# Turning the MLP's first rows inside the last expert's chunk, a new order of the first step, and block ends joined by two engines

**Profile.** One profiled execution on the slowest core, in us unless ns is written; L12 is line 12 of the kernel. 1 busy time (PEld: TensorE's weight loads), 2 busy tenths in 40 slices (PEclk: granted clock), 3 DMA queues, 4 the chain that ended last, 5 costly groups with the idle time before them and its releaser, 6 DMA issues.

```text
span 516.0 us, 9941 instructions
## 1 busy us (share of the span) xinstructions
PE 499.5 (97%) x3540; PEld 427.3 (83%) x3541; DVE 352.9 (68%) x832; ACT 308.2 (60%) x647; POOL 87.5 (17%) x139
## 2 busy tenths in 40 slices
PE   8999999999999999999999999999999999999995
PEld 3777777757999999998788888988988988989894
DVE  6788888858551555586577888686666578666656
ACT  4788777712341444475666776765666665656663
POOL 7000000002111111139602222007000001200001
PEclk9999999999999999999999999999999999999998
DMA  8399788731695699999610000004000000200002
GB/s 219 103 327 324 261 287 276 280 124 42 231 340 206 192 370 350 386 352 352 205 36 1 0 2 1 1 1 144 20 1 2 0 2 0 83 1 1 1 1 81
DMA packets 41268, 72.33 MB, mean 140 GB/s; under 512 B 4036, under 2 KB 11460, under 8 KB 41220
## 3 DMA queue, kind: packets, MB, share of 16 engines
q1 hardware_dynamic: 36402, 61.61, 34.7%
q0 software_dynamic: 2320, 7.60, 4.6%
q10 hardware_dynamic: 2498, 2.51, 1.4%
HBM read 57.56 MB, written 14.16 MB: 139 GB/s over the span
## 4 chain that ended last, share of the span: by engine, by line
PE 81%; DVE 8%; ACT 6%; issue 3%; DMA 1%; DVEq 0%; POOLq 0%; POOL 0%; ACTq 0%
PE ps_sum L2090 17%; PE ps_h L2001 12%; PE ps_y L1745 10%; PE ps_g L2071 7%; PE ps_g L2072 7%; PE ps_g L2078 7%; PE ps_qk L1766 4%; PE ps_turn L1796 4%; PE ps_pv L1828 4%; PE ps_pv L1809 2%; DVE acts L1613 1%; PE ps_pv L1842 1%; ACT acts L1116 1%; ACT below_zero L1120 1%; DVE acts L1598 1%
## 5 line engine op out<-in xcount | busy, mean ns | idle before, releaser
L1135 ACT ACTIVATE a_hi<-acts 128x512 fp32r<-128x512 f32 (+1 forms) x72 | 50.0, 702 | 54.2 <-DVE acts L1604 32.3
L2071 PE MATMUL ps_g<-x_hi,in_hi 128*128 128x512 f32 x184 | 73.3, 399 | 2.0 <-ACT x_hi L1098 0.9
L2072 PE MATMUL ps_g<-x_hi,in_lo 128*128 128x512 f32 x184 | 72.5, 394 | 0.0
L1617 DVE TENSOR_TENSOR a_lo<-acts,a_hi 128x512 fp32r<-128x512 f32 (+1 forms) x72 | 57.6, 802 | 20.1 <-ACT a_hi L1135 19.4
L1598 DVE SCALAR_TENSOR_TENSOR acts<-below_zero,acts 128x512 f32<-128x512 f32 x48 | 34.1, 711 | 51.0 <-ACT below_zero L1120 50.8
L2001 PEld LDWEIGHTS ps_h<-xg_t,up_w 128*128 128x128 f32 x576 | 65.6, 192 | 0.9 <-ACT xg_t L1059 0.2
L2001 PE MATMUL ps_h<-xg_t,up_w 128*128 128x128 f32 x576 | 65.9, 275 | 0.0
L977 ACT ACTIVATE prob<-prob,low 128x288 f32<-128x288 f32 (+1 forms) x96 | 48.2, 504 | 19.9 <-DVE low L1265 19.8
L2090 PE MATMUL ps_sum<-t_hi,a_hi 128*128 128x256 f32 x192 | 54.7, 285 | 3.5 <-DVE a_lo L1617 1.8
L2090 PE MATMUL ps_sum<-t_hi,a_lo 128*128 128x256 f32 x192 | 54.1, 282 | 0.0
L2090 PE MATMUL ps_sum<-t_lo,a_hi 128*128 128x256 f32 x192 | 54.1, 282 | 0.0
(11 more groups left out here) (231 smaller groups left out, 1094.2 us busy)
## 6 DMA issues: line engine op xcount, KB each, us to landing
raw<-in_moe_w SPq DMA_DIRECT2D x16, 1024.0 KB, 7.0
up_w<-in_moe_w SPq DMA_DIRECT2D x16, 1024.0 KB, 9.8
in_raw<-in_moe_w_in SPq DMA_DIRECT2D x4, 1024.0 KB, 9.0
out_t<-in_moe_w_out SPq DMA_DIRECT2D x4, 1024.0 KB, 10.7
rows<-zeros SPq DMA_DIRECT2D x2, 1792.0 KB, 11.5
v_pair<-in_v SPq DMA_DIRECT2D x8, 384.0 KB, 5.9
rows<-x_tok SPq DMA_DIRECT2D x6, 512.0 KB, 7.1
k_pair<-in_k SPq DMA_DIRECT2D x7, 432.0 KB, 4.6
```

Of the source, the lines that this page charges most:

```text
L1135: act.activation(a_hi[:, TO[part], :], acts[:, FROM[part], :], ACT.Copy).then_inc(a_hi_done[part], 1)
L1617: dve.tensor_tensor(a_lo[:, TO[part], :], acts[:, FROM[part], :], a_hi[:, TO[part], :], ALU.subtract).then_inc(a_lo_done[part], 1)
L2071: pe.matmul(to, high[:, c, :], x_hi[:, c, :], start=(c == 0), stop=False)
L2072: pe.matmul(to, low[:, c, :], x_hi[:, c, :], start=False, stop=False)
```

**Timings so far.**

| what | us |
|---|---|
| median of three runs | 517.78 (517.71 to 519.55) |
| profiled execution, its own time | 517.8 |
| its span in the trace | 516.0 |
| PE busy in the span | 499.5 (97%) |
| DVE / ACT / POOL busy | 352.9 / 308.2 / 87.5 |
| last expert's down products start, MLP's first up product starts | 236.46, 244.47 |
| the first up product's wait for the low parts of the rows | 0.39 |
| a load of a quarter of the input weights (1 MB), issue to landing, median | 9.0 |

**Reference program.**

```python
attn_out = softmax(scale * q @ k.T, kept: 4 sink columns and a window of 128) @ v     # 2 x 8 heads x 768 x 64
x = attn_out.transpose(0, 2, 1, 3).reshape(1536, 512)
# expert layer: 8 experts, 512 -> 1024 -> 512
do_compute = x @ w_skip > 0
e_idx = argmax(xc @ w_gate); gate_w = softmax(xc @ w_gate)[e_idx]
out[do_compute] = xc + gate_w * (relu(xc @ w1[e]) @ w2[e])      # other rows stay x
# MLP on all rows, 512 -> 2048 -> 512
h = x @ w_in
g = where(h > 0, h, exp(min(h, 0)) - 1)
return g @ w_out
```

**Patch.** The last chunk of the last expert is taken out of the loops on TensorE, ScalarE and VectorE (a register names it). In it TensorE turns the row tiles 1 to 3 between the two halves of the down products, ScalarE makes their high parts and VectorE their low parts there, before the chunk's result is copied; the splits of input weight pairs 2 and 3 go behind them. SyncE waits for the last of the gathers before the loads of the second quarter of the input weights and the third of the output weights, no longer behind them. The terms of step 0 are split ahead of the steps; in step 0 ScalarE clears the second half before it rounds the first. At a block's end ScalarE copies P7 and P1 out of PSUM, VectorE does five joins where it did seven, and GpSimd two; the joins stand at other places of the steps. At the very end the copies of P2 and P6 become one copy of P2, and the joins and stores are regrouped. The tile x_keep moves from under x_lo, and the tile there under row_sb.

```diff
@@ -785,11 +801,11 @@
             sp.wait_ge(lo_b, NPX)
             load_out(1)
 
+            sp.wait_ge(gathered[TB - 1], 16)
             sp.wait_ge(down_done, base_of(sp, E - 1) + 1)
             load_in(1)
             load_out(2)
 
-            sp.wait_ge(gathered[TB - 1], 16)
             sp.wait_ge(up_done, base_of(sp, E) * 2)
...
-            for event, count, first, cols in ((last_step, 3, 2, right), (last_pooled, 1, 0, right), (last_pooled, 2, 2, left),
-                                              (last_step, 6, 0, left)):
+            for event, count, first, cols in ((last_pooled, 1, 0, right), (last_step, 3, 0, left), (last_pooled, 2, 2, right),
+                                              (last_step, 4, 2, left)):
...
             for p in range(FP // 2, FP):
                 sum_terms(p)
+            def join_two_one(tb):
+                pool.wait_ge(out_step, 5 * tb + 3)
+                pool.tensor_tensor(row_sb[:, 2:4, right], row_sb[:, 2:4, right], p_one[:], ALU.add).then_inc(joined, 1)
+
+            def join_two_two(tb):
+                pool.wait_ge(p_seven_kept, tb + 1)
+                if tb:
+                    for i in range(2, TB):
+                        pool.wait_ge(out_stored[i], 16 * tb)
+                pool.wait_ge(out_step, 5 * tb + 4)
+                pool.tensor_tensor(row_sb[:, 2:4, left], row_sb[:, 0:2, left], u_three[:], ALU.add).then_inc(joined, 1)
...
-            for i in range(TB):
+            for i in range(2):
                 pool.wait_ge(out_stored[i], 16 * (NB - 1))
-            pool.wait_ge(sides_kept, 1)
+            pool.wait_ge(side_kept, 1)
             pool.tensor_tensor(row_sb[:, 0:2, right], p_one[:], side_two, ALU.add).then_inc(last_pooled, 1)
-            pool.wait_ge(last_step, 4)
-            pool.tensor_tensor(row_sb[:, 2:4, left], u_three[:], sum_two, ALU.add).then_inc(last_pooled, 1)
+            pool.wait_ge(out_step, 5 * (NB - 1) + 1)
+            pool.wait_ge(last_step, 1)
+            pool.tensor_tensor(row_sb[:, 2:4, right], row_sb[:, 2:4, right], sum_one, ALU.add).then_inc(last_pooled, 1)
...
-                turn_in(g + 1)
-                hook(2)
-                hook(3)
+                if not last:
+                    turn_in(g + 1)
+                    hook(2)
+                    hook(3)
+
+            def first_rows(i, end):
+                if i:
+                    act.wait_ge(x2_turned, i)
+                else:
+                    act.wait_ge(xg_turned, end + 1)
+                act.activation(x_hi[:, :, i * P:(i + 1) * P], ps_x2[i][:], ACT.Copy).then_inc(x2_hi_done, 1)
...
+            final = final_of(act, bases[0], lambda g: chunk(g, lambda j: None))
+            chunk(final, lambda j: split_in_expert(E - 1, j, None, None, lambda p: in_hi_pair(act, p),
+                                                   lambda p: out_hi_pair(act, p)), last=True)
+            for i in range(TB):
+                first_rows(i, end)
+            for p in (2, 3):
+                in_hi_pair(act, p)
...
-            def keep_p_one(tb):
-
-                act.wait_ge(early_done, (tb + 1) * FP)
+            def keep_first_two(tb):
+
+                act.wait_ge(first_summed, tb + 1)
                 if tb:
-                    act.wait_ge(out_step, 7 * tb)
+                    act.wait_ge(out_step, 5 * tb)
+                    act.wait_ge(joined, 2 * tb)
+                act.activation(u_three[:], ps_sum[P7][:], ACT.Copy).then_inc(p_seven_kept, 1)
                 act.activation(p_one[:], ps_sum[P1][:], ACT.Copy).then_inc(p_one_kept, 1)
...
+                if s == 0:
+
+                    clear(s, 1)
+                    high(s, 0)
+                    exponential(s, 1)
+                    high(s, 1)
+                    return
+                if deferred(s - 1):
                     high(s - 1, 2)
-                    high_terms(s - 1, 1)
-                if not after_start(s):
-                    high(s, 0)
+                    if s > 1:
+                        high_terms(s - 1, 1)
+                if starts_block(s):
+                    keep_first_two(tb - 1)
+                high(s, 0)
                 high_terms(s, 0)
-                if starts_block(s):
-                    keep_p_one(tb - 1)
                 if s in LATE:
                     what, n = LATE[s]
                     (in_hi_pair if what == "in" else out_hi_pair)(act, n)
@@ -1180,8 +1231,6 @@
                 if ends_block(s):
                     next_rows()
                 exponential(s, 1)
-                if after_start(s):
...
-            def keep_sides():
-
-                for n, (side, product) in enumerate(((side_two, P2), (side_six, P6))):
-                    act.wait_ge(block_summed, 3 * (NB - 1) + n + 1)
-                    act.activation(side, ps_sum[product][:], ACT.Copy).then_inc(sides_kept, 1)
-
-            for i in range(TB):
-                first_rows(i)
+            high_terms(0, 0)
+            high_terms(0, 1)
             act.wait_ge(y_copied, end + 1)
             store_rows(end - 1)
             for s in range(STEPS):
                 superstep(s)
-            keep_p_one(NB - 1)
-            keep_sides()
+            keep_first_two(NB - 1)
+            act.wait_ge(block_summed, 3 * (NB - 1) + 1)
+            act.activation(side_two, ps_sum[P2][:], ACT.Copy).then_inc(side_kept, 1)
...
+            def beside_last(j):
+                split_in_expert(E - 1, j, None, None, lambda p: in_lo_pair(dve, p), lambda p: out_lo_pair(dve, p))
+                if j == NP:
+                    first_rows()
...
+            final = final_of(dve, bases[0], lambda g: chunk(g, lambda j: None))
+            chunk(final, beside_last)
+            for p in (2, 3):
+                in_lo_pair(dve, p)
...
+            def join(tb, step, to, a, product):
+
+                if step > 2:
+                    dve.wait_ge(out_step, 5 * tb + step - 1)
                 dve.tensor_tensor(to, a, ps_sum[product][:], ALU.add).then_inc(out_step, 1)
+
+            def sum_four(tb):
+                dve.wait_ge(p_seven_kept, tb + 1)
+                dve.wait_ge(early_done, (tb + 1) * FP)
+                if tb:
+                    dve.wait_ge(out_stored[2], 16 * tb)
+                    dve.wait_ge(out_stored[3], 16 * tb)
+                join(tb, 1, row_sb[:, 2:4, right], u_three[:], P4)
 
             def c_one_one(tb):
                 dve.wait_ge(p_one_kept, tb + 1)
+                dve.wait_ge(block_summed, 3 * tb + 1)
                 if tb:
                     dve.wait_ge(out_stored[0], 16 * tb)
                     dve.wait_ge(out_stored[1], 16 * tb)
-                joined(tb, 1, row_sb[:, 0:2, right], p_one[:], P2, 1)
+                join(tb, 2, row_sb[:, 0:2, right], p_one[:], P2)
 
             def u_two(tb):
-                joined(tb, 2, p_one[:], p_one[:], P6, 2)
-
-            def u_three_sum(tb):
-                joined(tb, 3, u_three[:], p_one[:], P7, 0)
-
-            def c_two_one(tb):
-                if tb:
-                    dve.wait_ge(out_stored[2], 16 * tb)
-                    dve.wait_ge(out_stored[3], 16 * tb)
-                joined(tb, 4, row_sb[:, 2:4, right], u_three[:], P4, 0)
+                dve.wait_ge(block_summed, 3 * tb + 2)
+                join(tb, 3, p_one[:], p_one[:], P6)
 
             def u_four(tb):
-                joined(tb, 5, p_one[:], p_one[:], P5, 3)
-
-            def c_two_two(tb):
-                joined(tb, 6, row_sb[:, 2:4, left], u_three[:], P5, 0)
+                dve.wait_ge(block_summed, 3 * tb + 3)
+                join(tb, 4, row_sb[:, 0:2, left], p_one[:], P5)
 
             def c_one_two(tb):
-                joined(tb, 7, row_sb[:, 0:2, left], p_one[:], P3, 0)
+                dve.wait_ge(late_done, (tb + 1) * FP)
+                dve.wait_ge(joined, 2 * tb + 2)
+                join(tb, 5, row_sb[:, 0:2, left], row_sb[:, 0:2, left], P3)
...
+                sum_four(last)
                 dve.wait_ge(p_one_kept, NB)
-                step(1, u_three[:], p_one[:], ps_sum[P7][:])
-                step(2, sum_one, u_three[:], ps_sum[P4][:])
-                for i in range(TB):
-                    dve.wait_ge(out_stored[i], 16 * (NB - 1))
-                dve.wait_ge(block_summed, 3 * (NB - 1) + 2)
-                dve.wait_ge(sides_kept, 2)
-                step(3, row_sb[:, 2:4, right], sum_one, ps_sum[P6][:])
+                dve.wait_ge(block_summed, 3 * last + 2)
+                step(1, sum_one, p_one[:], ps_sum[P6][:])
                 dve.wait_ge(block_summed, 3 * NB)
-                step(4, sum_two, side_six, ps_sum[P5][:])
+                step(2, sum_two, sum_one, ps_sum[P5][:])
                 dve.wait_ge(late_done, STEPS)
-                step(5, sum_three, sum_two, ps_sum[P3][:])
-                step(6, row_sb[:, 0:2, left], sum_three, p_one[:])
+                for i in range(2):
+                    dve.wait_ge(out_stored[i], 16 * last)
```

(129 more changed lines are left out.)

30 lines of the change are left out of this document (5 added, 25 removed).

**Effect.** Faster: a run takes 0.92% less time than it did.

| | before | changed |
|---|---|---|
| median of the runs, us | 518.54 (4 runs, 517.71 to 519.55) | 513.80 (4 runs, 513.37 to 514.19) |
| ratio, 95% interval | | 0.9908 (0.9883 to 0.9932) |
| profiled execution, us | 517.8 | 513.52 |
| its span, us | 516.0 | 511.7 |

What follows compares the result with a forecast made beforehand. From 236 us on TensorE was taken to bound the kernel, with short gaps before it and a serial tail. Gains of 2.0 + 1.5 + 1.0 = 4.5 us from 517.8 gave 513.3, rounded up to 513.4, range 511.4 to 516.4.

Steps and rivals of the forecast that it cites:

- the start of the MLP: From the turns through the first step: less idle time and waiting on TensorE, together 2.0 us gained.
- the block ends: Over two block ends, product waits for joined rows (1.2 us) and the P7 sum (0.6) shrink: 1.5 of 1.8 us gained.
- the tail: Behind the P6 product: ScalarE's copy and hand-over go (about 0.8 us), last sum shortens by 0.2; 1.0 us gained.
- Turns between the down products: Start of the MLP: copies and subtractions behind the turns are hidden, gaining 0.9 us plus 0.3 of 0.39 for low parts.
- The order of the first step: First MLP step: earlier term splits and second clear before first rounding save 0.8 of the third product's 1.17 us wait.
- The other side: Input weights' second quarter loads 9 us later if the gather lands no earlier: about 519.5 us; less likely, slower 0.06.

**Why the prediction was right: the sum held, its three terms did not.**

The forecast was 513.4 us (511.4 to 516.4) from 517.8, by 2.0 us at the start of the MLP, 1.5 at the block ends and 1.0 in the tail. Measured were 513.8 us, a ratio of 0.9908 (0.9883 to 0.9932). In the trace the three parts gave 1.6, 2.6 and 0.5 us. **The main cause of the gain is the block ends**, 2.6 of the 4.8 us: TensorE no longer waits for VectorE to empty the banks of the products P7 and P4. With block ends and tail changed alone the kernel took 514.73 us, 3.4 us less than the kernel before, which took 518.15 beside it.

That the total came so near is luck: 0.9 us too much for the turns and the first step together, 0.5 that nobody counted, 1.1 too little for the block ends and 0.5 too much for the tail nearly cancel. Which waits would go was foreseen rightly in two of the three places; in the first step it was not.

- *Block ends: counted 1.5 of 1.8 us of waits, measured 2.64.* The waits were the right ones, the size was not. The forecast took the idle times from the table of waits (0.30 and 0.59 us at each end) as the whole loss. Start to start, a wait also costs the overlap of the product before it and a slower first product behind it: products that flow 0.12 us apart lay 0.58 and 0.87 us apart around the two waits and 0.19 right behind them, 1.35 us at each end, and 1.30 and 1.34 came back. The Trainium skill, in TensorE: Matmul & The Clock Gate, section Step-by-step: what each phase is for, says that the drain of one matmul overlaps the fill of the next only in a stream; the trace agrees in that a product behind a wait costs 0.23 us more than the idle time shown; how much of this is the lost overlap within TensorE, no run here tells.
- *Two engines for the joins: not what paid.* With GpSimd's two sums given back to VectorE, a step across a block end took 10.58 and 10.57 us, against 10.64 and 10.60 with GpSimd and 11.94 before. What paid is that P7 is copied out by ScalarE and P4 joined by VectorE about 8 us sooner; how much of it each of the two gave no run separates, but the table of waits had put 0.6 us on P7 and 1.2 on P4.
- *Turns between the down products: counted 1.2, measured 1.4 us.* The first up product no longer stands idle (0.88 us before), as argued. With the old order of the first step kept in both, the kernel with the turns between the down products was 1.38 us ahead, at step 3 of the MLP's 24, of the one with the turns behind them. The loads were ordered as in the changed kernel in the one and as before in the other; with the turns between, their order alone changed nothing.
- *The order of the first step: counted 0.8, measured -0.3.* This step of the argument failed. It moved work on ScalarE and looked at ScalarE only. The splits of the terms and of two weight pairs came to stand ahead of VectorE's first activation, 3.29 + 1.83 us without a gap, so that the activation began at 250.10 with its input ready at 248.6; TensorE's one wait of 1.17 us became two of 0.91 and 0.25. With the old order put back alone, so that only the weight pairs stood ahead of it, the activation began at 248.34, the kernel took 512.98 us (the changed one 513.80) and was 0.29 us ahead at step 3. With the weight pairs' subtractions moved behind step 0 instead, step 1 came 1.2 us sooner and step 3 no sooner (513.54 us).
- *Half a microsecond that nobody counted.* With the start of the MLP put back as before, step 3 still came 0.49 us sooner, with TensorE's wait of 0.5 us for a clear at 278.6 gone. The likeliest source is that VectorE makes a step's difference ahead of the leftover low parts, so that the rounding waiting for it starts 1.25 us sooner, counted from the last expert's chunk; no run undid that alone.
- *Tail: counted 1.0, measured 0.5.* The sums behind the P6 product end 1.1 us sooner after it, as counted: the ScalarE copy is gone and the last sum (0.69 us, not 1.07) meets only the last 0.1 us of GpSimd's. Half was given back by the stores, which the sum had left as they were: the span ends 3.42 us after the last sum instead of 2.85. The last store was issued 0.24 us after its sum, behind its predecessor, instead of 0.02, and took 3.18 us from its issue to the end instead of 2.83; why it took longer no run shows.
- *The other side, 519.5 us, if the second quarter of the input weights came late.* It did not happen: the last gather landed by 237.44, not 239.71, once the two loads no longer ran beside it, and the load took 5.3 us where 9 were counted. The weights landed at 242.74, and ScalarE had used the time for the copies of the rows. The loads put back alone changed nothing (513.62 us). That the danger was real shows the kernel with the turns behind the down products and the split of these weights ahead of the copies: ScalarE stood 6.2 us for the load, the first up product started after 3.64 us of idle time, the granted clock fell to 0.50 for the products behind it (about 2.5 us more in that trace), and the kernel took 516.87 us. With the turns between and the copies ahead of the split, the late load cost nothing; turns and split were moved together, so no run tells which of the two would have been enough.
- The three parts add up to 4.76 us, and the untouched first part came out 0.43 us later in that trace, which leaves the 4.3 us between the spans.

**What to carry to other kernels.**

Price a wait of TensorE by the distance between the starts of the products around it, not by the idle time in the table; here a third of the loss lay outside that column. When the sums in PSUM have to be emptied between blocks, let the banks that the next block needs first be emptied first; who does the last joins made no difference here. When work is moved ahead on one helper, follow what stands behind it on the other helper: a first step that hangs on both is not shortened by moving the queue. And look at what TensorE does behind a long wait: here 3.64 us of idle time were followed by about 5 us at a granted clock of 0.50.

**What the runs showed of the hardware that was not expected.**

- A VectorE activation with both inputs in SBUF (128x512) takes 0.69 us alone and took 1.67 us when it started at 344.22, inside a GpSimd sum of two SBUF tiles that ran to 345.34. The joins with one input in PSUM kept their 0.69 us beside GpSimd (342.74 beside the sum at 342.78). The Trainium skill, in SBUF — State Buffer, section Who interferes with whom, says that a VectorE instruction with two SBUF inputs contends with a GpSimd instruction that reads SBUF, and that one with at most one SBUF input, outside the two-port modes, does not; the traces agree. The same two subtractions of weight pairs took 3.29 us beside GpSimd's sums and 2.35 us when moved to 254.45.
- An indirect gather issued at 231.81 with two loads of 1 MB issued from 229.53 on had landed by 240.19, 8.4 us later; issued at 232.01 without them it had landed by 237.44, 5.4 us later.
- After 3.64 us without a product TensorE's granted clock was 0.50, and products of 512 columns started 0.43 us apart instead of 0.23, from 247.86 to 252.98; 0.88 us without one, in the kernel before, left the granted clock at 1.00. Not every execution of the slower kernel shows a lower mean clock.
